# Low halves of a kernel's wide weights: formed by ScalarE and an accumulating DMA in place of a GpSimd subtraction

## The chip, the cores and the metric

The kernel runs on one core of a Trainium2 chip. The metric is the device time of one execution in microseconds (us). Engines are named as in the profile: PE is TensorE's matmul, PEld its weight load, DVE is VectorE, ACT is ScalarE, POOL is GpSimd, SP is SyncE, which here only starts DMAs.

## What is computed

Three layers on a batch of 2 sequences of 768 tokens, all in float32. First comes retention attention with 8 heads of 64, then a mixing layer whose weights are multiplied from both sides, then a gated feed-forward layer. Cut to what the change touches:

```python
x = attention(q, k, v)                              # [2, 768, 512]
theta = x @ w_theta
zr, zi = x * cos(theta), x * sin(theta)
u = x + (w_tok_r @ zr + w_tok_i @ zi)               # "mix": 768x768 weights over tokens
x = u + max(u @ w_ch, 0)                            # "ch":  512x512
h = gelu(x @ w_in);  u, v = split(h)                # "in_v", "in_u": 512x512 each
v = w_sg @ (norm(v) * g_ln) + b_sg                  # "sg":  768x768 over tokens
out = x + (u * v) @ w_out                           # "out": 512x512
```

## The kernel before

The matmuls that matter run in a reduced float32 format, named F32R in the code. To keep precision, each operand A is split into a high half, A rounded to that format, and a low half, A minus the high half. A product is then three matmuls: high by high, high by low and low by high (line 441).

**Two stages.** The first is a software pipeline over 12 chunks of 128 tokens (6 per sequence). In iteration i of line 496 PE does the scores and state of chunk i, transposes chunk i-2 (L404), adds the carried state (L381, function `carried`), computes theta of chunk i-2 (L417), and forms the outputs (L391). ACT moves the results out of PSUM: `store_x` writes `xh` (L539) and `x` (L540), `store_xn` writes `xn` (L548), `to_whole` rounds theta (L554, L556), `sine` and `cosine` follow. POOL scales q and k (`scale_q` L801, `scale_k` L813) and multiplies `zr = xn * cos` (`real`, L820). DVE masks scores, splits x and multiplies `zi`.

The second stage is ten wide phases one after the other on PE: mix, ch for both batches, then in_v and in_u for each batch, then sg and out for both. All their matmuls are on L442. A phase walks over k, the tiles of 128 rows of its contraction. For each k it goes through all its PSUM banks, 8 of 128x384 or, in in_v, 6 of 128x512, with three matmuls per bank; the last two k are taken together, bank by bank. Before a tile k, PE waits in `wait_tile` for two things: that DVE has finished the low half of the activation tile (semaphore `split_lo`), and, in the first batch alone, that the low half of weight tile k is there.

**Weights.** There are 34 wide weight tiles in the order in which they are needed: 12 of mix (128x768), 4 of ch, 8 of in, 6 of sg (128x768) and 4 of out (the others 128x512). SP loads each from DRAM into one of four slots of `stage` (`load_weight`, L313). ACT copies the slot into the high half, which rounds it (L597 in `split_weight`), and POOL subtracts the high half from the slot and writes the low half (L826), which ends in the semaphore `w_ready`. A slot may be loaded again when the low half of its tile is done. The first two mix tiles (PRE = 2) are split inside the attention loop, in iterations 3 and 4; the others follow behind it, since their space is used by the attention stage until then: tiles 2 and 3 wait for the last attention output, tile 4 and later (YDEAD = 4) for the last `zr` and `zi`. From there ACT alternates one split of an activation tile into `ring` (L581) with one weight tile. The sg and out tiles are split while ACT empties PSUM banks with a Gelu (L640) in in_u.

Each engine executes its own list in the order of the code, so an instruction that waits holds up all that stands behind it on the same engine.

```python
def wait_tile(k):                                    # PE, lines 446 to 449
    pe.wait_ge(split_lo, p.tile0 + k + 1)
    if p.b == 0:
        pe.wait_ge(w_ready, first[p.name] + k + 1)
...
for n in range(PRE, YDEAD):                          # POOL, lines 851 to 855
    split_weight(n)
real(NCH - 1)
for n in range(YDEAD, first["sg"]):
    split_weight(n)
```

Of the kernel before, what the change touches and what calls it, by code (L numbers as in the profile page):

```python
# [8 lines left out]
ALU = mybir.AluOpType  # L9
ACT = mybir.ActivationFunctionType  # L10
# [5 lines left out]
def build(nc, qT, kT, k, v, w_theta, w_tok_rT, w_tok_iT, w_ch, w_in, w_sgT, b_sg, w_out,  # L16
# [9 lines left out]
    DT = D // P  # L26
# [8 lines left out]
    EPS = 1e-6  # L35

    IN_SLOTS, STAGE, RING, AHEAD = 2, 4, 5, 3
    WARM, WARM_COLS = 5, 256

    ctx = ExitStack()  # L40
    with ctx:
# [10 lines left out]
        def at(name, shape, dt, offset):  # L52
            return nc.alloc_sbuf_tensor_at(name, shape, dt, offset=offset)
# [12 lines left out]
        stage = at("stage", [P, STAGE, S], F32, at_stage)  # L66
# [70 lines left out]
        def sem(name):  # L137
            sems[name] = ctx.enter_context(nc.semaphore(name))
            return sems[name]
# [35 lines left out]
        wtheta_hi_ready = sem("wtheta_hi_ready")  # L175
        wtheta_ready = sem("wtheta_ready")
        w_hi_ready = sem("w_hi_ready")
        w_ready = sem("w_ready")
        split_hi = sem("split_hi")
        split_lo = sem("split_lo")  # L180
        ring_used = sem("ring_used")
# [19 lines left out]
        weights, first = [], {}  # L201
# [67 lines left out]
        def end_of(name, b):  # L269
            p = next(p for p in phases if p.name == name and p.b == b)  # L270
            return p.full0 + p.n_banks
# [13 lines left out]
        def _(sp):  # L285
# [20 lines left out]
            def load_weight(n):  # L306
                slot = n % STAGE
                if n >= 2 * STAGE:
                    sp.wait_ge(w_ready, n - 2 * STAGE + 1)
                elif n >= STAGE:  # L310
                    sp.wait_ge(wtheta_ready, n - STAGE + 1)
                src = theta_tiles[n][0] if n < DT else weights[n - DT][1]
                sp.dma_start(stage[:, slot, 0:src.shape[1]], src).then_inc(stage_in[slot], 16)  # L313

            load_scores(0)
            for n in range(DT):
                load_weight(n)
# [9 lines left out]
            for n in range(DT + PRE, DT + len(weights)):  # L327
                load_weight(n)
# [10 lines left out]
        def _(pe):  # L339
# [81 lines left out]
            def wide(p):  # L421
# [24 lines left out]
                def wait_tile(k):  # L446
                    pe.wait_ge(split_lo, p.tile0 + k + 1)
                    if p.b == 0:
                        pe.wait_ge(w_ready, first[p.name] + k + 1)

                def wait_bank(n):
                    if n in p.before:
# [16 lines left out]
                for k in range(p.k - 2):  # L469
# [5 lines left out]
                    if p.frees:  # L475
                        mm.then_inc(ring_used, 1)

                wait_tile(p.k - 2)
                wait_tile(p.k - 1)
                for n in range(p.n_banks):  # L480
# [42 lines left out]
        def _(act):  # L523
# [59 lines left out]
            def split_weight(n):  # L583

                name, src, hi, lo = weights[n]
                slot = (n + DT) % STAGE
                act.wait_ge(stage_in[slot], 16 * ((n + DT) // STAGE + 1))
                if n == PRE:
                    act.wait_ge(y_done, NCH)
                if n == YDEAD:  # L590
                    act.wait_ge(zr_ready, NCH)
                    act.wait_ge(zi_ready, NCH)
                if n == first["in_v"]:
                    act.wait_ge(bank_full, end_of("mix", B - 1))
                if n == first["out"]:
                    act.wait_ge(bank_full, end_of("ch", B - 1))
                act.activation(hi, stage[:, slot, 0:src.shape[1]], ACT.Copy).then_inc(w_hi_ready, 1)  # L597

            for i in range(NCH + 2):
                if 1 <= i <= NCH:  # L600
# [23 lines left out]
            for p, until in zip(phases, split_until):  # L624
# [7 lines left out]
                if p.by == "act":  # L632
                    for n in range(p.n_banks):
                        act.wait_ge(bank_full, p.full0 + n + 1)
                        if p.name == "in_v":
                            dst, src = vg[:, p.b * CHUNKS + n, :], banks[n][:, :]
                        else:
                            t0 = p.b * S + n % 2 * HALF
                            dst, src = ug[:, n // 2, t0:t0 + HALF], banks[n][:, 0:HALF]
# [149 lines left out]
        def _(pool):  # L789
# [32 lines left out]
            def split_weight(n):  # L822

                name, src, hi, lo = weights[n]
                pool.wait_ge(w_hi_ready, n + 1)
                pool.tensor_tensor(lo, stage[:, (n + DT) % STAGE, 0:src.shape[1]], hi, ALU.subtract).then_inc(w_ready, 1)  # L826

            def norm_factors(b):
                s = slice(b * CHUNKS, (b + 1) * CHUNKS)
# [75 lines left out]
```

## Time and profile before

| what | value |
|---|---|
| median of 3 timed runs | 382.71 us (381.51 to 382.84) |
| the profiled execution's own time | 380.43 us |
| its span (first to last instruction) | 378.7 us |
| mean granted TensorE clock, of full speed | 0.995 |
| busy PE / PEld | 367.9 us (97%) / 343.7 us (91%) |
| busy DVE / ACT / POOL | 185.8 us (49%) / 131.8 us (35%) / 114.4 us (30%) |
| moved by DMA | 29.21 MB, mean 77 GB/s |

The span covers the instructions; the profiled execution's own time has 1.7 us more around them. Busy times of different engines overlap and don't add up. An engine's low share says nothing on its own of the moments at which another engine waits for it. In the rows further down a line number belongs to the kernel before; `<-` in square brackets names what ended an idle time.

### The profile page before, as it was taken

What the parts mean: (1) busy time and instruction counts of PE and PEld (TensorE: products, weight loads), DVE (VectorE), ACT (ScalarE), POOL (GpSimd) and SP (SyncE); (2) the same over time, 40 slices, a digit from 0 to 9 for tenths busy, and PEclk for the clock granted to TensorE, in tenths of its full rate; (3) what the DMA queues carried; (4) which work ended last, traced back from release to release, by engine and by line L of the source; (5) the groups of instructions that cost most, each with busy time, mean ns of one, the idle gap of its engine ahead of it and who ended that gap; (6) DMA issues with size and microseconds to landing.
All of it is one profiled execution on the core that took longest, in us unless ns stands there. A gap on an engine that the chain in (4) does not pass through costs nothing.

```text
span 378.7 us, 6029 instructions
## 1 busy us (share of the span) xinstructions
PE 367.9 (97%) x2490; PEld 343.7 (91%) x2490; DVE 185.8 (49%) x267; ACT 131.8 (35%) x213; POOL 114.4 (30%) x82
## 2 busy tenths in 40 slices
PE   6699999999999999999999999999999999999996
PEld 4577787878999999999999998898899999999996
DVE  3857885665597243111364551551360238267514
ACT  3156756667573301211141422455227211202100
POOL 4644985613899300000033510129015000000000
PEclk9899999999999999999999999999999999999999
DMA  8945363440244200000002220005000000000314
GB/s 283 392 159 190 115 224 113 166 143 0 85 151 128 85 29 0 0 2 0 2 28 85 84 83 2 0 2 166 28 2 0 2 0 0 3 1 2 130 37 166
DMA packets 15292, 29.21 MB, mean 77 GB/s; under 512 B 1824, under 2 KB 4000, under 8 KB 15264
## 3 DMA queue, kind: packets, MB, share of 16 engines
q1 hardware_dynamic: 14544, 27.92, 21.7%
q10 hardware_dynamic: 720, 0.89, 0.7%
q8 instruction: 20, 0.33, 0.3%
q14 instruction: 8, 0.07, 0.1%
HBM read 25.67 MB, written 3.15 MB: 76 GB/s over the span
## 4 chain that ended last, share of the span: by engine, by line
PE 90%; issue 3%; POOL 2%; DVE 2%; DMA 1%; ACT 1%; ACTq 0%; POOLq 0%
PE bank L442 55%; PE ypair L442 19%; PE bank L417 8%; PE ypair L391 2%; PE bank L350 2%; PE bank L404 1%; PE bank L365 1%; DMA table<-in_tables 1%; PE ypair L381 1%; DVE wtheta_lo L660 1%; POOL ks L813 1%; POOL qs L801 1%; POOL zr L820 0%; DVE am L679 0%; POOL cmask L840 0%
## 5 line engine op out<-in xcount | busy, mean ns | idle before, releaser
L442 PE MATMUL bank<-wtok,ring 128*128 128x384 f32 x432 | 78.6, 334 | 0.0
L442 PEld LDWEIGHTS bank<-wtok,ring 128*128 128x128 f32 x432 | 75.3, 188 | 0.1
L442 PE MATMUL bank<-wsg_hi,ring 128*128 128x384 f32 x144 | 38.3, 334 | 0.0
L826 POOL TENSOR_TENSOR win_lo<-stage,win_hi 128x512 fp32r<-128x512 f32 x8 | 13.2, 1661 | 74.6 <-ACT win_hi L597 74.6
L697 DVE TENSOR_TENSOR ring<-x,ring 128x768 fp32r<-128x768 f32 x16 | 16.7, 1048 | 31.3 <-ACT ring L581 31.3
L581 ACT ACTIVATE ring<-x 128x768 fp32r<-128x768 f32 x16 | 13.5, 846 | 46.3 <-PE bank L442 46.3
L442 PE MATMUL ypair<-wtok,ring 128*128 128x384 f32 x144 | 28.5, 334 | 0.0
L826 POOL TENSOR_TENSOR wtok<-stage,wtok 128x768 fp32r<-128x768 f32 x12 | 25.6, 2162 | 7.5 <-ACT wtok L597 7.5
L697 DVE TENSOR_TENSOR ring<-zi,ring 128x512 fp32r<-128x512 f32 x12 | 16.0, 1355 | 23.0 <-ACT ring L581 23.0
L442 PEld LDWEIGHTS bank<-wsg_hi,ring 128*128 128x128 f32 x144 | 26.1, 188 | 0.0
L442 PEld LDWEIGHTS ypair<-wtok,ring 128*128 128x128 f32 x144 | 25.3, 188 | 0.0
L442 PE MATMUL bank<-ring,win_hi 128*128 128x384 f32 x96 | 24.4, 334 | 0.0
L442 PE MATMUL bank<-ring,wch_hi 128*128 128x384 f32 x96 | 24.3, 334 | 0.0
L442 PE MATMUL bank<-ring,wout_hi 128*128 128x384 f32 x96 | 24.3, 334 | 0.0
L442 PE MATMUL bank<-wsg_lo,ring 128*128 128x384 f32 x72 | 24.0, 334 | 0.0
L820 POOL TENSOR_TENSOR zr<-xn,cos 128x512 f32<-128x512 f32 x12 | 17.4, 1453 | 21.0 <-ACT cos L571 21.0
L697 DVE TENSOR_TENSOR ring<-zr,ring 128x512 fp32r<-128x512 f32 x12 | 15.2, 1295 | 16.0 <-ACT ring L581 15.9
L801 POOL TENSOR_TENSOR qs<-q_in,qdec 128x512 f32<-128x512 f32 x12 | 16.9, 1409 | 15.1 <-PE ypair L391 9.7
L442 PE MATMUL bank<-win_hi,ring 128*128 128x512 f32 x64 | 20.7, 390 | 0.0
L417 PE MATMUL bank<-wtheta_hi,xh 128*128 128x512 f32 x48 | 20.0, 416 | 0.0
L697 DVE TENSOR_TENSOR ring<-vg,ring 128x512 fp32r<-128x512 f32 x12 | 8.0, 690 | 24.1 <-ACT ring L581 24.1
L417 PE MATMUL bank<-wtheta_lo,xh 128*128 128x512 f32 x48 | 18.8, 392 | 0.0
(108 smaller groups left out, 746.0 us busy)
## 6 DMA issues: line engine op xcount, KB each, us to landing
q_in<-in_qT SPq DMA_DIRECT2D x12, 256.0 KB, 3.8
kT_in<-in_kT SPq DMA_DIRECT2D x12, 256.0 KB, 4.0
outT<-x SPq DMA_DIRECT2D x16, 192.0 KB, 1.9
k_in<-in_k SPq DMA_DIRECT2D x11, 256.0 KB, 4.2
v_in<-in_v SPq DMA_DIRECT2D x11, 256.0 KB, 2.7
stage<-in_w_tok_rT SPq DMA_DIRECT2D x6, 384.0 KB, 4.9
stage<-in_w_tok_iT SPq DMA_DIRECT2D x6, 384.0 KB, 3.2
stage<-in_w_sgT SPq DMA_DIRECT2D x6, 384.0 KB, 2.9
```

What stands on the lines that cost most here:

```text
L350: mm = pe.matmul(banks[r][:, p * P:(p + 1) * P], kT_in[rs, slot, p * P:(p + 1) * P], qs[rs, i % 2, p, :], start=True, stop=True)
L365: mm = pe.matmul(bank_delta[r * HD:(r + 1) * HD, p * HD:(p + 1) * HD], ks[:, i % 2, h * HD:(h + 1) * HD], v_in[:, i % IN_SLOTS, h * HD:(h ...
L381: pe.matmul(ypair[o * HD:(o + 1) * HD, r, j * P:(j + 1) * P], st[rs, (i - 1) % CHUNKS % 2, p, :], qs[rs, i % 2, p, :], start=(j == 0), sto ...
L391: mm = pe.matmul(ypair[o * HD:(o + 1) * HD, r, j * P:(j + 1) * P], v_in[:, slot, h * HD:(h + 1) * HD], am[:, i % 2, r, 2 * j + o, :], star ...
L404: mm = pe.transpose(bank_xn[:, m * P:(m + 1) * P], x[:, m, i * P:(i + 1) * P], ident[:, :])
L417: mm = pe.matmul(bank_theta[i % 2][:, :], a, w[:, m, :], start=(m == 0 and n == 0), stop=(m == DT - 1 and n == 2))
L442: mm = pe.matmul(banks[n][:, 0:cols], still[a], move[w], start=(k == 0 and j == 0), stop=(k == p.k - 1 and j == 2))
L581: act.activation(ring[:, r % RING, 0, 0:src.shape[1]], src, ACT.Copy).then_inc(split_hi, 1)
L697: dve.tensor_tensor(ring[:, r % RING, 1, 0:n], src, ring[:, r % RING, 0, 0:n], ALU.subtract).then_inc(split_lo, 1)
L801: pool.tensor_tensor(qs[:, i % 2, :, :], q_in[:, slot, :].rearrange("p (m t) -> p m t", m=PAIRS), qdec[:, :, :], ALU.mult).then_inc(q_read ...
L820: pool.tensor_tensor(zr[:, i, :], xn[:, i % 2, :], cos[:, i % 2, :], ALU.mult).then_inc(zr_ready, 1)
L826: pool.tensor_tensor(lo, stage[:, (n + DT) % STAGE, 0:src.shape[1]], hi, ALU.subtract).then_inc(w_ready, 1)
```

## The change

ACT makes a second pass over the staged tile and writes it, with its sign turned and rounded as before, into the place of the low half. POOL then issues a DMA that reads the weight tile once more from DRAM and adds it to what stands there, so that the low half becomes the weight minus its high half. Four semaphores, `low_filled`, are used in turn, and POOL waits before the DMA of tile n until that of tile n-4 has landed. PE waits for the landing. A stage slot is free as soon as ACT has made its two passes.

```diff
+    LOWS = 4
...
-        w_ready = sem("w_ready")
+        low_filled = [sem(f"low_filled{n}") for n in range(LOWS)]
...
             def load_weight(n):
                 slot = n % STAGE
                 if n >= 2 * STAGE:
-                    sp.wait_ge(w_ready, n - 2 * STAGE + 1)
+                    sp.wait_ge(w_hi_ready, n - 2 * STAGE + 1)
...
                 def wait_tile(k):
                     pe.wait_ge(split_lo, p.tile0 + k + 1)
                     if p.b == 0:
-                        pe.wait_ge(w_ready, first[p.name] + k + 1)
+                        w = first[p.name] + k
+                        pe.wait_ge(low_filled[w % LOWS], 16 * (w // LOWS + 1))
...
-                act.activation(hi, stage[:, slot, 0:src.shape[1]], ACT.Copy).then_inc(w_hi_ready, 1)
+                act.activation(hi, stage[:, slot, 0:src.shape[1]], ACT.Copy)
+                act.activation(lo, stage[:, slot, 0:src.shape[1]], ACT.Copy, scale=-1.0).then_inc(w_hi_ready, 1)
...
                 name, src, hi, lo = weights[n]
                 pool.wait_ge(w_hi_ready, n + 1)
-                pool.tensor_tensor(lo, stage[:, (n + DT) % STAGE, 0:src.shape[1]], hi, ALU.subtract).then_inc(w_ready, 1)
+                if n >= LOWS:
+                    pool.wait_ge(low_filled[n % LOWS], 16 * (n // LOWS))
+                pool.dma_start(lo, src, accum_op=ALU.add).then_inc(low_filled[n % LOWS], 16)
```

How the order of the work moves shows at three places. The first is ACT in iteration 3 of the attention loop, where the first mix tile is split between `to_whole` and the next `store_x`. Before:

```order
L556 ACTIVATE whole<-whole 128x512
L597 ACTIVATE wtok<-stage 128x768
L539 ACTIVATE xh<-ypair 128x2x2x128
L540 ACTIVATE x<-ypair 128x2x2x128
L562 ACTIVATE sin<-frac 128x512
```

Changed (the lines of the changed file stand two lower here):

```order
L558 ACTIVATE whole<-whole 128x512
L599 ACTIVATE wtok<-stage 128x768
L600 ACTIVATE wtok<-stage 128x768
L541 ACTIVATE xh<-ypair 128x2x2x128
L542 ACTIVATE x<-ypair 128x2x2x128
L564 ACTIVATE sin<-frac 128x512
```

The two stores of x stand one 128x768 activation later; the same holds in iteration 4. The second place is ACT behind the attention loop, where mix tiles 2 and 3 are split ahead of the last sine and cosine. Before:

```order
L597 ACTIVATE wtok<-stage 128x768 x2
L562 ACTIVATE sin<-frac 128x512
L571 ACTIVATE cos<-size,half_pi 128x512
L581 ACTIVATE ring<-zr 128x512
L597 ACTIVATE wtok<-stage 128x768
```

Changed:

```order
L599 ACTIVATE wtok<-stage 128x768
L600 ACTIVATE wtok<-stage 128x768
L599 ACTIVATE wtok<-stage 128x768
L600 ACTIVATE wtok<-stage 128x768
L564 ACTIVATE sin<-frac 128x512
L573 ACTIVATE cos<-size,half_pi 128x512
L583 ACTIVATE ring<-zr 128x512
L599 ACTIVATE wtok<-stage 128x768
L600 ACTIVATE wtok<-stage 128x768
```

The last sine, the last cosine and the split of the third activation tile stand two activations later. The third place is POOL at the same point. Before:

```order
L820 TENSOR_TENSOR zr<-xn,cos 128x512 x4
L826 TENSOR_TENSOR wtok<-stage,wtok 128x768 x2
L820 TENSOR_TENSOR zr<-xn,cos 128x512
L826 TENSOR_TENSOR wtok<-stage,wtok 128x768 x8
L826 TENSOR_TENSOR wch_lo<-stage,wch_hi 128x512 x4
```

Changed:

```order
L823 TENSOR_TENSOR zr<-xn,cos 128x512 x4
L831 DMA wtok<-in_w_tok_rT 128x768 x2
L823 TENSOR_TENSOR zr<-xn,cos 128x512
L831 DMA wtok<-in_w_tok_rT 128x768 x2
L831 DMA wtok<-in_w_tok_iT 128x768 x6
L831 DMA wch_lo<-in_w_ch 128x512 x4
```

Each subtraction has become one DMA at the same place in POOL's list.

## Rows read from the trace of the kernel before

**Rows 1.** Busy time by stretch: from:to, length, each engine, clock, DMA share, GB/s.

```profile
33.00:45.00 12.00, 11.65 (x128) 9.13 (x126) 10.66 (x13) 7.58 (x15) 10.65 (x7) 1.00 0.54 176
45.00:93.40 48.40, 47.75 (x499) 37.73 (x498) 33.49 (x51) 31.93 (x57) 25.52 (x20) 1.00 0.37 126
93.40:139.00 45.60, 45.60 (x265) 45.60 (x264) 26.93 (x20) 20.29 (x32) 30.54 (x16) 1.00 0.31 99
```

**Rows 2.** Timeline of PE in the attention loop: start, us, engine, line, tiles.

```profile
35.04 0.67 PE L381 MATMUL ypair<-qs,st 64*64 64x128 f32 x16
...
38.59 1.09 PE L391 MATMUL ypair<-am,v_in 128*64 128x128 f32 x16
...
41.71 0.67 PE L381 MATMUL ypair<-qs,st 64*64 64x128 f32 x16 [0.35 <-ACT x L540]
...
82.23 0.67 PE L381 MATMUL ypair<-qs,st 64*64 64x128 f32 x16 [0.65 <-ACT x L540]
```

**Rows 3.** Timeline of ACT in iterations 3 and 4 of the loop.

```profile
33.00 0.83 ACT L597 ACTIVATE wtok<-stage 128x768 fp32r<-128x768 f32 x1
...
34.21 0.59 ACT L540 ACTIVATE x<-ypair 128x512 f32<-128x512 f32 x1
...
38.69 0.60 ACT L554 ACTIVATE whole<-bank 128x512 f32<-128x512 f32 x1
...
41.07 0.59 ACT L540 ACTIVATE x<-ypair 128x512 f32<-128x512 f32 x1
```

**Rows 4.** Timeline of ACT where the mix phase begins.

```profile
95.06 1.56 ACT L597 ACTIVATE wtok<-stage 128x768 fp32r<-128x768 f32 x2
...
97.66 0.62 ACT L581 ACTIVATE ring<-zr 128x512 fp32r<-128x512 f32 x1
102.08 0.85 ACT L597 ACTIVATE wtok<-stage 128x768 fp32r<-128x768 f32 x1 [3.81 <-POOL zr L820]
```

**Rows 5.** Timeline of POOL: the split of the first mix tile, in the loop.

```profile
33.90 1.82 POOL L826 TENSOR_TENSOR wtok<-stage,wtok 128x768 fp32r<-128x768 f32 x1 [5.50 <-ACT wtok L597]
```

**Rows 6.** The chain that ended last, in order of time, at the mix phase's start.

```profile
93.42 2.10 PE bank L442 x12
95.53 1.04 PE ypair L442 x6
...
99.69 1.04 PE ypair L442 x6
```

**Rows 7.** DMA issues: line, count, KB each, median us from issue to landing.

```profile
stage<-in_w_tok_iT SPq DMA_DIRECT2D x6, 384.0 KB, 3.2
stage<-in_w_sgT SPq DMA_DIRECT2D x6, 384.0 KB, 2.9
stage<-in_w_in SPq DMA_DIRECT2D x8, 256.0 KB, 2.5
```

**Rows 8.** Line L313, the stage loads: SP's issue (ns), and times to landing.

```profile
L313 SPq DMA_DIRECT2D stage<-in_w_tok_iT x6: 327/328/328, 98.1 to 111.7; - x6
...
DMA to landing us min/median/max: 2.4/3.0/6.5
```

**Rows 9.** Timeline of DVE: low halves of the third and of a later activation tile.

```profile
98.52 2.33 DVE L697 TENSOR_TENSOR ring<-zr,ring 128x512 fp32r<-128x512 f32 x1
...
127.43 0.69 DVE L697 TENSOR_TENSOR ring<-zr,ring 128x512 fp32r<-128x512 f32 x1 [3.47 <-ACT ring L581]
```

**Rows 10.** Timeline of POOL at the mix phase's start.

```profile
95.96 4.34 POOL L826 TENSOR_TENSOR wtok<-stage,wtok 128x768 fp32r<-128x768 f32 x2 [0.58 <-ACT wtok L597]
```

**Rows 11.** Timeline of ACT in in_u of the first batch.

```profile
252.35 0.49 ACT L640 ACTIVATE ug<-bank 128x384 f32<-128x384 f32 x1 [0.19 <-PE bank L442]
252.74 0.84 ACT L597 ACTIVATE wsg_hi<-stage 128x768 fp32r<-128x768 f32 x1
253.47 0.48 ACT L640 ACTIVATE ug<-bank 128x384 f32<-128x384 f32 x1
```

**Rows 12.** Timeline of PE in the in_v phase that follows.

```profile
262.65 0.61 PE L442 MATMUL ypair<-win_hi,ring 128*128 128x512 f32 x2
```

## The prediction

> **What bounds the kernel now.** I read the busy time by stretch first [rows 1]. From 45 us to the end of the first mix phase PE is busy in all but 0.65 us of 94.0, and in the 12 us before that in all but 0.35 us; in the mix phase it never stops, at full granted clock. So the kernel is bound by PE almost everywhere, and there is next to nothing that relief on another engine could give back. The timeline of PE [rows 2] says where those two stops lie: both are in front of L381, and both end with ACT's store of x. That is the thread to follow: ACT, not POOL, is the engine that PE waits for, and the change takes work from POOL and gives work to ACT. The second place to look at is the start of the mix phase, where weight tiles 2 to 11 are split just ahead of their use; there the question is not how busy an engine is but when each low half is there, and when PE asks for it.
>
> **What the relief of POOL is worth: nothing.** POOL loses 34 subtractions, 1.82 us for the first [rows 5], 4.34 us for two at the mix phase's start [rows 10]. None of them is what PE waits for: both stops name ACT [rows 2]. If both went away altogether, 0.35 + 0.65 = 1.0 us would be gained, and they can't, since ACT gets longer.
>
> **The second pass in the attention loop: +1.3 us.** Two 128x768 passes in a row take 1.56 us where one takes 0.83 [rows 3, 4], so each added pass costs ACT 0.73 us. In iteration 3 it stands ahead of both stores of x. Before, the store ends at 34.21 + 0.59 = 34.80 and PE starts L381 at 35.04 without a wait; the handover takes 0.05 us (41.07 + 0.59 = 41.66, PE at 41.71), so 0.19 us were to spare. PE now waits 0.73 - 0.19 = 0.54 us. In iteration 4 PE waits already, and the chain to that wait starts at PE itself: theta ends, L391 starts at 38.59, ACT's rounding follows at 38.69 [rows 3], then the weight tile, then the stores. The first delay moves that whole chain, and the second pass lengthens it by a full 0.73 us. PE has no later gap to win it back in: the 0.65 us stop at 82.23 hangs on the same order of ACT's work behind theta, so it moves along. Sum 0.54 + 0.73 = 1.27 us. Nearest bounds: 0.7 if only one of the two counts, 1.5 if both count in full.
>
> **The low half of mix tile 2: +0.8 us.** PE begins the mix phase at 93.42; one tile is 24 matmuls and takes 99.69 - 95.53 = 4.16 us [rows 6], so tile 2 is asked for at 93.42 + 8.32 = 101.74. Its two ACT passes start at 95.06 and end at 95.06 + 1.56 = 96.62 [rows 4]; both times move by the 1.27 us above, since ACT here follows PE's last theta. That leaves 5.1 us from POOL's go to the landing. The trace shows no DMA of POOL and none that accumulates, so I build its time from the plain loads of the same tile. A load of 384 KB lands 3.2 us after its issue [rows 7]. Reading the destination moves 384 KB more: 128 KB cost 2.9 - 2.5 = 0.4 us [rows 7], hence 1.2. POOL's issue takes the place of SP's 0.33 us [rows 8]; between that and the 1.82 us subtraction that it replaces [rows 5] I take 1.0, which adds 0.7. And the stage load of tile 6, which waited for POOL's low half of tile 2, now waits for ACT's second pass only, so it starts at the same moment and shares the queues: at most its own 1.2 us, of which I take 0.8. Sum 3.2 + 1.2 + 0.7 + 0.8 = 5.9 us, and a wait of 0.8 us. The ends: 2.9 us as the quickest plain load of this size, no wait; 6.5 us as the slowest landing [rows 8] with 1.2 and 1.5 on top, 9.2 us, a wait of 4.1 us.
>
> The Trainium skill, "DMA: Bandwidth & Descriptors", section "Anatomy of one DMA — SWDGE (gpsimd) path", fits a POOL-issued DMA by 2.0 us plus the bytes at 436 GB/s. For 384 KB that is 2.9 us, as in the row of the w_sg loads; with the data counted twice the estimate is 3.8 us, no wait, and the sum would stop at 1.3 us, which is the first rival.
>
> **What I cost at nothing, and its cover.** Tile 3: its passes end at 96.62 + 1.5 = 98.1, and with 5.9 us it is there at 104.0, asked for at 105.9. Tiles 4 to 11: tile 4 waits for the last zr. The last sine and cosine on ACT come 1.5 us later, but POOL is no longer in 4.3 us of subtractions then [rows 10], so I leave its start at 102.08 [rows 4]; two passes and 5.9 us give 109.5, asked for at 110.1 + 0.8. After that ACT needs 0.62 + 2 x 0.73 = 2.1 us for an activation tile and a weight tile, PE 4.16, so the lead grows. The third activation tile: ACT writes its high half 1.5 us later, at 99.2 instead of 97.66; DVE needed 2.33 us for its low half beside POOL's subtractions and ended at 100.85 [rows 9], a like one with POOL idle takes 0.69 us [rows 9]; beside the last zr I allow 1.5 us from 99.8, 101.3 against 101.74: a cover of 0.4 us. The ch and in weights have tens of us. The sg weights are split while ACT empties banks: a bank with one pass took 253.47 - 252.35 = 1.12 us [rows 11], with two 1.85, so bank 5 is emptied at 252.35 + 5 x 1.85 + 0.49 = 262.1, and PE's next use is at 262.65 + 0.23 = 262.9 [rows 12]: a cover of 0.8 us. If it went, PE would stop for the difference once. SP's loads all start earlier than before. Behind POOL's DMAs stand only the last zr and the norm factors; its new wait for the DMA four tiles back is long met at PE's pace.
>
> **Sum.** 1.3 + 0.8 = 2.1 us. On the profiled execution's 380.43 us that is 382.5; it ran 2.3 us below the median of the timed runs, so I put the same 2.1 us on the median: 382.7 + 2.1 = **384.8 us**. A measurement of this kernel can tell about 0.5% from no change, here 1.9 us.
>
> **Rivals.**
> - **The DMA lands in time: 384.0 us.** It decides at 5.1 us from go to landing. For it: plain loads of this size need 2.9 to 3.2 us [rows 7], and with the second read 4.4. Against it: an issue of unknown length and the stage load beside it. Only the 1.3 us of the loop stay, not slower by the measure above.
> - **The accumulating DMAs can't keep pace: 396 us.** Ten tiles have to come within the mix phase, and the last two are asked for together at 93.42 + 10 x 4.16 = 135.0. With the first there at 102.5 and one every p us, PE is short of 102.5 + 9p - 135.0; that passes 0.8 us from p = 3.7 on, and at p = 5 it is 12.5 us, so 382.7 + 1.3 + 12.5 = 396.5. Against it: by the rows 384 KB cost 1.2 us, twice that 2.4, and four are in flight. The Trainium skill, "Collectives: The Full Stack", section "The bandwidth ceiling: the fold count and why AG ≠ RS ≠ AR", says that the add in a DMA costs no time of its own and that the second source read halves the rate; by it this rival would fall, and no row here shows it.
> - **POOL's issue is dear: 388.8 us.** In the loop the DMA stands ahead of zr, which ACT's next store waits for. The subtraction ended at 35.72 [rows 5]; the DMA's go comes at 33.00 + 1.56 = 34.56, so an issue under 1.2 us is no loss. From about 2 us on each further us delays PE in both iterations and in mix tile 2 too. At 3 us: 1 + 1 in the loop and 2.0 more at tile 2, 2.1 + 4.0 = 6.1 us.
> - **Nothing is lost, or a stop goes: 381.7 to 382.7 us.** It would need ACT's second pass to be hidden, against both L381 rows; the most is the 1.0 us above.
>
> **How the numbers follow.** The forecast case (a wait of 0.3 to 3 us at tile 2) has 0.45, the landing in time 0.33, dear issue 0.10, lost pace 0.08, no loss 0.04. Same within 0.5%: the landing in time, the low end of the forecast case (0.06) and a part of the last, together 0.40. Faster by more: 0.03, since the rows hold only 1.0 us. Slower: 0.57. The range goes from 383.2, a little under the first rival, to 388.8, the dear issue and the slowest landing built above (1.3 + 4.1); it leaves out the lost pace and the gain.
>
> **What would show it.** In the profile after: L381 with waits for ACT of about 0.5 us and 1.1 us in iterations 4 and 5; a wait of PE of about 0.8 us at the first matmul of mix tile 2, for a POOL DMA, and none at tiles 3 to 11; landings of these DMAs near 6 us; no wait of PE in in_v. I am wrong if PE waits at mix tiles 3 to 11, if POOL's issues take over 2 us each, or if L381 starts as early as before.

## The result and the profile after

The kernel before took 382.68 us (median), the changed one 389.97 us (four runs, 385.33 to 392.04). The ratio is 1.012 [1.0078, 1.0161], or +4.6 us; of the change it counts 388.33 and 385.33 us alone and leaves out the two slowest as disturbed, one of them the profiled one, whose two main losses the repeat's profile shows again. The same changed kernel run again beside 13 runs of before on one chip gives 390.05 (389.12 to 391.72) against 381.68 us, a ratio of 1.0238 [1.018, 1.0297], or +8.4 us. I forecast 384.8 us, +2.1: slower is right, the size is less than half of either. The two executions that the ratio counts lie within my range (383.2 to 388.8), the other six of the eight above it.

The page's busy times, and the new DMA queue (packets, MB, share of 16 engines' span), of the changed kernel:

```profile
PE 371.4 (95%) x2490; PEld 346.6 (89%) x2490; DVE 171.8 (44%) x267; ACT 152.3 (39%) x247; POOL 80.0 (21%) x82
...
q0 software_dynamic: 4896, 11.27, 16.7%
```

POOL has lost its subtractions, ACT has gained 34 passes, and queue 0, which carries POOL's DMAs, is new. PE's own work is the same 2490 matmuls, so whatever was lost is PE standing still, or PE at a lower clock. The waits of PE (us in total, times, longest) tell where:

```profile
PE ypair L392 <- DVE am L682: 6.0, 3, 3.1
PE ypair L382 <- ACT x L542: 3.3, 3, 2.1
PE bank L443 <- DMA wtok<-in_w_tok_rT: 2.5, 1, 2.5
```

The lines are numbered one higher than in the kernel before: L382 is the old L381, L392 the old L391, L443 the old L442. The first row holds one wait of 3.1 us at the start of the loop, as before, and two new ones. I had expected the second row and the third; the first I had not. The timeline of PE in iterations 3 to 6 shows the four stops there, to set beside [rows 2], where the only stop up to 51 us is one of 0.35:

```profile
33.18 1.09 PE L392 MATMUL ypair<-am,v_in 128*64 128x128 f32 x16
37.03 0.67 PE L382 MATMUL ypair<-qs,st 64*64 64x128 f32 x16 [0.47 <-ACT x L542]
...
42.22 1.09 PE L392 MATMUL ypair<-am,v_in 128*64 128x128 f32 x16 [1.55 <-DVE am L682]
...
47.13 0.67 PE L382 MATMUL ypair<-qs,st 64*64 64x128 f32 x16 [2.14 <-ACT x L542]
...
52.17 1.09 PE L392 MATMUL ypair<-am,v_in 128*64 128x128 f32 x16 [1.40 <-DVE am L682]
...
58.24 0.99 PE L392 MATMUL ypair<-am,v_in 128*64 128x128 f32 x14
```

From the L392 at 33.18 to the one at 58.24 are 25.06 us. The same stretch before went from 31.73 to 51.37, 19.64 us: the loop loses 5.4 us. The 0.47 is my 0.54. The waits for `am` are new, and DVE's timeline shows what stands in front of `am`:

```profile
37.01 4.46 DVE L673 TENSOR_TENSOR xl<-x,xh 128x512 fp32r<-128x512 f32 x1 [0.91 <-ACT x L542]
41.40 0.68 DVE L682 TENSOR_TENSOR am<-bank,cmask 128x512 f32<-128x512 f32 x1
...
47.11 4.31 DVE L673 TENSOR_TENSOR xl<-x,xh 128x512 fp32r<-128x512 f32 x1 [1.15 <-ACT x L542]
```

A subtraction of two 128x512 tiles that took 1.45 us before takes 4.46. POOL's timeline beside it:

```profile
36.34 1.02 POOL L831 DMA_DIRECT2D wtok<-in_w_tok_rT  x1 [6.48 <-ACT wtok L600]
37.13 1.55 POOL L823 TENSOR_TENSOR zr<-xn,cos 128x512 f32<-128x512 f32 x1
38.38 1.55 POOL L804 TENSOR_TENSOR qs<-q_in,qdec 128x512 f32<-128x512 f32 x1
39.63 1.29 POOL L816 TENSOR_TENSOR ks<-k_in,table 128x512 f32<-128x512 f32 x1
```

`xl` is asked for at 37.01, behind the issue of the DMA and just before POOL's three multiplications. It ends at 41.47, which is 0.55 us after the last of them (39.63 + 1.29 = 40.92). So, as the experiments will show, DVE did not get to its work while POOL's run lasted. The late `am` makes PE wait at L392, and `size` and `cos` behind it make ACT's next stores late, hence the 2.14 at L382.

The second place is mix tile 2:

```profile
111.13 3.88 PE L443 MATMUL bank<-wtok,ring 128*128 128x384 f32 x12 [2.46 <-DMA wtok<-in_w_tok_rT]
```

PE waits 2.46 us instead of my 0.8, and the 12 matmuls behind the wait take 3.88 us where the first 12 of the phase took 2.27. The stretches of the changed kernel around this row (from:to, length, busy time of each engine, granted clock, DMA share, GB/s) show what stood beside it:

```profile
108.70:111.10 2.40, 0.00 (x0) 0.00 (x0) 0.69 (x1) 2.40 (x5) 0.88 (x1) 1.00 1.03 247
111.13:115.01 3.88, 3.88 (x13) 3.88 (x14) 1.39 (x2) 3.88 (x7) 1.72 (x2) 0.56 1.05 256
```

The DMA engines are full (1.03), and the granted clock behind the wait is 0.56 of full speed, most of the stretch at the lower level of 1.2 GHz: 3.88 - 2.27 = 1.6 us more. This profiled execution took 391.6 us, 11.2 more than the profiled one of before. 5.4 in the loop, 2.5 and 1.6 at tile 2 are 9.5 of it; another 1.45 us were already there at the L392 of iteration 3 (33.18 against 31.73), ahead of anything that the change touches.

### The profile page after: what moved, and what is told of

It reads as the page before. It is cut to its first block, busy times and chain, and to the rows that moved or that the text cites. A ratio compares the mean times of both kernels' runs of the same rounds, so it can differ in the third digit from the quotient of the medians.

```text
span 389.9 us, 6093 instructions
## 1 busy us (share of the span) xinstructions
PE 371.4 (95%) x2490; PEld 346.6 (89%) x2490; DVE 171.8 (44%) x267; ACT 152.3 (39%) x247; POOL 80.0 (21%) x82
## 3 DMA queue, kind: packets, MB, share of 16 engines
q0 software_dynamic: 4896, 11.27, 16.7%
## 4 chain that ended last, share of the span: by engine, by line
PE 84%; issue 6%; DMA 3%; DVE 2%; POOL 2%; ACT 2%; ACTq 0%; POOLq 0%; DVEq 0%
PE bank L443 52%; PE ypair L443 18%; PE bank L418 6%; PE ypair L392 2%; PE bank L351 2%; DMA wtok<-in_w_tok_rT 2%; PE bank L366 1%; PE bank L405 1%; DMA table<-in_tables 1%; PE ypair L382 1%; DVE wtheta_lo L663 1%; POOL ks L816 1%; POOL qs L804 1%; DVE am L682 1%; ACT whole L556 0%
## 5 line engine op out<-in xcount | busy, mean ns | idle before, releaser
L443 PE MATMUL bank<-wtok,ring 128*128 128x384 f32 x432 | 80.4, 339 | 2.5 <-DMA wtok<-in_w_tok_rT 2.5
L443 PEld LDWEIGHTS bank<-wtok,ring 128*128 128x128 f32 x432 | 76.7, 191 | 2.8 <-DVE ring L700 2.7
L443 PE MATMUL bank<-wsg_hi,ring 128*128 128x384 f32 x144 | 38.3, 334 | 0.0
L700 DVE TENSOR_TENSOR ring<-x,ring 128x768 fp32r<-128x768 f32 x16 | 15.2, 957 | 35.1 <-ACT ring L583 35.1
L443 PE MATMUL ypair<-wtok,ring 128*128 128x384 f32 x144 | 28.5, 334 | 0.0
L443 PEld LDWEIGHTS bank<-wsg_hi,ring 128*128 128x128 f32 x144 | 26.1, 188 | 0.0
L443 PEld LDWEIGHTS ypair<-wtok,ring 128*128 128x128 f32 x144 | 25.4, 188 | 0.0
L700 DVE TENSOR_TENSOR ring<-zi,ring 128x512 fp32r<-128x512 f32 x12 | 8.3, 693 | 37.4 <-ACT ring L583 37.4
L443 PE MATMUL bank<-ring,win_hi 128*128 128x384 f32 x96 | 24.4, 334 | 0.0
L443 PE MATMUL bank<-ring,wch_hi 128*128 128x384 f32 x96 | 24.3, 334 | 0.0
L443 PE MATMUL bank<-ring,wout_hi 128*128 128x384 f32 x96 | 24.3, 334 | 0.0
L443 PE MATMUL bank<-wsg_lo,ring 128*128 128x384 f32 x72 | 24.0, 334 | 0.0
L831 POOL DMA_DIRECT2D win_lo<-in_w_in x8 | 6.9, 858 | 80.7 <-ACT win_lo L600 80.7
L823 POOL TENSOR_TENSOR zr<-xn,cos 128x512 f32<-128x512 f32 x12 | 16.2, 1350 | 24.6 <-ACT cos L573 24.6
L443 PE MATMUL bank<-win_hi,ring 128*128 128x512 f32 x64 | 20.7, 390 | 0.0
L804 POOL TENSOR_TENSOR qs<-q_in,qdec 128x512 f32<-128x512 f32 x12 | 16.7, 1396 | 16.7 <-PE ypair L392 11.4
L392 PEld LDWEIGHTS ypair<-am,v_in 128*64 128x64 f32 x192 | 11.1, 144 | 9.9 <-issue 9.9
L392 PE MATMUL ypair<-am,v_in 128*64 128x128 f32 x192 | 14.0, 290 | 6.0 <-DVE am L682 6.0
L673 DVE TENSOR_TENSOR xl<-x,xh 128x512 fp32r<-128x512 f32 x12 | 18.3, 1522 | 2.8 <-ACT x L542 2.8
L583 ACT ACTIVATE ring<-vg 128x512 fp32r<-128x512 f32 x12 | 7.3, 629 | 30.5 <-PE bank L443 30.5
```

The lines of the kernel that those rows point to most:

```text
L392: mm = pe.matmul(ypair[o * HD:(o + 1) * HD, r, j * P:(j + 1) * P], v_in[:, slot, h * HD:(h + 1) * HD], am[:, i % 2, r, 2 * j + o, :], star ...
L443: mm = pe.matmul(banks[n][:, 0:cols], still[a], move[w], start=(k == 0 and j == 0), stop=(k == p.k - 1 and j == 2))
L583: act.activation(ring[:, r % RING, 0, 0:src.shape[1]], src, ACT.Copy).then_inc(split_hi, 1)
L673: dve.tensor_tensor(lo, xT, hi, ALU.subtract).then_inc(xl_ready, 1)
L700: dve.tensor_tensor(ring[:, r % RING, 1, 0:n], src, ring[:, r % RING, 0, 0:n], ALU.subtract).then_inc(split_lo, 1)
L804: pool.tensor_tensor(qs[:, i % 2, :, :], q_in[:, slot, :].rearrange("p (m t) -> p m t", m=PAIRS), qdec[:, :, :], ALU.mult).then_inc(q_read ...
```

## The experiments

The expectations use letters. Theory A is the prediction's own sum: a second ACT pass in the loop, a short wait at tile 2. Theory B is the loop: DVE's `xl` kept waiting by POOL's run of multiplications, because of the DMA issue ahead of them (B1) or because the run is merely later, or unbroken (B2). Theory C is mix tile 2: the low half lands late because stage loads share the DMA engines. Theory D is a cost of the DMAs or the second passes elsewhere. Each expectation says in numbers what its letter means for that run.

**The change again.** No edit; run beside the kernel before on one chip.

> The changed kernel once more, for a second profile and more times. Theory A (the loss in the attention loop is ACT's second pass alone): PE waits only in front of L382, 0.5 and 1.1 us, and xl (L673) takes at most 1.5 us. Theory B (lock-out: zr, held back by the second pass and by the issue of the DMA, runs on POOL without a break with qs and ks, and DVE's two-input subtraction xl can't start before that run ends): xl takes over 4 us in iterations 4 and 5, PE waits some 3 us in front of L392 and 2 us more than before in front of L382, and a run is quick when these waits are short. In the mix phase both expect a wait for tile 2 of 1 to 3 us. Time 385 to 392 us.

390.05 us, ratio 1.0238 [1.018, 1.0297]. The loop takes 57.93 - 32.76 = 25.17 us, 5.53 more than before, with `xl` at 4.46 and 4.29 us. One of the two new waits for `am` is gone, but nothing is won by it: behind the stop of 2.13 us at L382 PE ran from 48.12 to 51.50 at a granted clock of 0.50, where it had stayed at 1.00 behind the stop of 2.14 us in the first profile. At tile 2:

```profile
111.30 2.35 PE L443 MATMUL bank<-wtok,ring 128*128 128x384 f32 x12 [2.94 <-DMA wtok<-in_w_tok_rT]
```

```profile
108.36:111.30 2.94, 0.00 (x1) 0.03 (x1) 0.69 (x1) 2.94 (x6) 1.05 (x2) 1.00 1.03 234
111.30:113.65 2.35, 2.35 (x13) 2.35 (x14) 0.96 (x2) 2.35 (x5) 1.23 (x2) 1.00 1.08 269
```

The wait is longer than in the first profile, yet the clock stays at 1.00. So the fall of the clock is not a fixed price of the wait. 5.53 + 2.94 = 8.5 us, and the medians differ by 8.4: two places hold the whole loss.

**The first two tiles by subtraction.** Mix tiles 0 and 1, the ones split in the loop, as in the kernel before; 32 low halves by DMA.

```diff
+                if n < SUB:
+                    pool.tensor_tensor(lo, stage[:, (n + DT) % STAGE, 0:src.shape[1]], hi, ALU.subtract).then_inc(w_ready, 1)
+                    return
```

(SUB is 2; ACT makes one pass for these tiles, SP and PE wait for `w_ready`.)

> Mix tiles 0 and 1, the two in the attention loop, as in the kernel before: one pass on ACT and a subtraction on POOL; the other 32 tiles as in the change. A and B both expect the loop as before (0.35 us in front of L382, no wait in front of L392, xl at most 1.5 us) and what is left is the mix phase: a wait of 1 to 3 us for tile 2, and 1.6 us more where TensorE's clock falls behind it: 384 to 387 us. If the time stays at that of the change, the loop was not where it goes.

386.18 us, 1.0129 [1.0057, 1.0202]. The loop stretch is 50.45 - 30.84 = 19.61 us: the loop's loss is gone. Tile 2 still waits, 3.14 us, with 3.68 us for the 12 matmuls behind. The next six take 1.44 instead of 1.20. 3.14 + 1.41 + 0.24 = 4.8 us; the medians differ by 4.5 us (386.18 - 381.68).

**The second pass alone.** The kernel before with ACT's second pass added; POOL subtracts as it did, over the second pass's result.

```diff
-                act.activation(hi, stage[:, slot, 0:src.shape[1]], ACT.Copy).then_inc(w_hi_ready, 1)
+                act.activation(hi, stage[:, slot, 0:src.shape[1]], ACT.Copy)
+                act.activation(lo, stage[:, slot, 0:src.shape[1]], ACT.Copy, scale=-1.0).then_inc(w_hi_ready, 1)
```

> The kernel before with ACT's second pass added for all 34 tiles (its result is overwritten) and POOL's subtractions kept; no accumulating DMA. A: L382 waits 0.5 and 1.1 us in iterations 4 and 5, nothing else, +1.3 us, 384.0 us. B, if the lateness of zr alone makes the lock-out: xl over 3 us and 4 to 5 us lost in the loop, 387 us. B, if it takes the DMA's issue on POOL in front of zr: as A, 384.0 us.

384.31 us, 1.0076 [1.0045, 1.0106]. The timeline of PE (the waits and the two ends of the stretch):

```profile
30.47 1.09 PE L391 MATMUL ypair<-am,v_in 128*64 128x128 f32 x16
34.33 0.67 PE L381 MATMUL ypair<-qs,st 64*64 64x128 f32 x16 [0.47 <-ACT x L540]
...
41.82 0.67 PE L381 MATMUL ypair<-qs,st 64*64 64x128 f32 x16 [1.16 <-ACT x L540]
...
51.44 1.09 PE L391 MATMUL ypair<-am,v_in 128*64 128x128 f32 x16
...
102.75 2.35 PE L442 MATMUL bank<-wtok,ring 128*128 128x384 f32 x12 [0.88 <-DVE ring L698]
```

The stretch is 20.97 us, 1.33 more than before, by the two waits of my sum. POOL's run and `xl` here, by the timelines of POOL and of DVE:

```profile
33.38 1.81 POOL L827 TENSOR_TENSOR wtok<-stage,wtok 128x768 fp32r<-128x768 f32 x1 [6.24 <-ACT wtok L598]
35.15 1.74 POOL L821 TENSOR_TENSOR zr<-xn,cos 128x512 f32<-128x512 f32 x1
```

```profile
34.31 1.43 DVE L671 TENSOR_TENSOR xl<-x,xh 128x512 fp32r<-128x512 f32 x1 [0.91 <-ACT x L540]
```

Here too POOL is busy without a gap, and as late as the second pass makes it, yet `xl` gets in where POOL goes from its subtraction to `zr` (35.15) and ends at 35.74. Lateness alone does not keep `xl` out: B2 falls. The last PE row is a stop at the low half of the third activation tile, for which I had allowed a cover of 0.4 us in the change. It belongs to this run: POOL's two subtractions still stand in front here, DVE's `zi` takes 2.26 us beside them, and the low half ends at 102.70, 0.83 us after PE asked (102.75 - 0.88 = 101.87).

**The DMA behind `zr`.** POOL issues the two DMAs of the loop one iteration later, after `zr`.

```diff
-                if 3 <= i < 3 + PRE:
-                    split_weight(i - 3)
                 if i >= 3:
                     real(i - 3)
+                if 4 <= i < 4 + PRE:
+                    split_weight(i - 4)
```

> The change with POOL's two DMAs in the loop one iteration later and behind zr, so that zr waits neither for the second pass nor for the issue. B: xl back under 1.6 us, no wait in front of L392, L382 waits for ACT's second pass alone (0.5 and 1.1 us): the loop loses 1.3 us instead of 5.4; with 1 to 3 us for mix tile 2 that is 385 to 387 us. If xl still takes over 3 us, the lock-out has another cause than the place of the DMA.

387.86 us, 1.015 [1.0066, 1.0234]. L392 no longer waits, L382 waits 0.47 and 1.08, and the stretch is 54.17 - 33.24 = 20.93 us, 1.29 more than before. DVE's timeline shows `xl` short again:

```profile
37.08 0.69 DVE L673 TENSOR_TENSOR xl<-x,xh 128x512 fp32r<-128x512 f32 x1 [0.91 <-ACT x L542]
```

All of the loop's surplus over my term hangs on where the DMA stands. Tile 2 waits 2.45 us and then takes 3.56 for 12 matmuls, at a granted clock of 0.60, and 1.58 instead of 1.20 for the next six.

**`zr` as late as in the change, with no DMA ahead.** POOL waits for the second pass at the DMA's old place, and issues the DMA behind `zr`.

```diff
                 if 3 <= i < 3 + PRE:
-                    split_weight(i - 3)
+                    pool.wait_ge(w_hi_ready, i - 2)
                 if i >= 3:
                     real(i - 3)
+                if 4 <= i < 4 + PRE:
+                    split_weight(i - 4)
```

> The change, but in the loop zr waits on POOL for ACT's second pass as in the change while the DMA itself is issued one iteration later, behind zr: so zr, qs and ks run as late and as close together as in the change, with no DMA issue in front of them. B1 (it is the issue of the DMA in front that makes POOL's next instructions run into each other, the next beginning 0.3 us before the one ahead ends, so that DVE never gets its second input): xl back under 1.6 us, L392 without a wait, loop loss about 1.3 us. B2 (any unbroken run of POOL's two-input instructions locks DVE out, whatever stands in front): xl over 3 us and a loop loss near 5.5 us. The mix phase as in the change, so 385 to 388 us by B1, 389 to 391 us by B2.

The times spread widely (381.63 to 391.12, median 387.67), and the ratio, 1.009 [1.0029, 1.0151], says little; the traces say more. In the two iterations of the change `xl` takes 0.89 us, although POOL's three multiplications begin only when ACT's second pass is done: it is asked for at 36.97, while `zr` runs, and gets in where `zr` gives way to `qs`:

```profile
36.97 0.89 DVE L673 TENSOR_TENSOR xl<-x,xh 128x512 fp32r<-128x512 f32 x1 [0.91 <-ACT x L542]
```

But where the second DMA now stands, one iteration later, it is held up again, by the timelines of POOL and DVE:

```profile
50.34 0.87 POOL L831 DMA_DIRECT2D wtok<-in_w_tok_rT  x1
50.95 1.59 POOL L804 TENSOR_TENSOR qs<-q_in,qdec 128x512 f32<-128x512 f32 x1
52.21 1.33 POOL L816 TENSOR_TENSOR ks<-k_in,table 128x512 f32<-128x512 f32 x1
```

```profile
51.43 2.67 DVE L673 TENSOR_TENSOR xl<-x,xh 128x512 fp32r<-128x512 f32 x1
```

It ends at 54.10, again 0.55 us behind the end of POOL's run (53.54). The lock-out follows the DMA issue to its new place, and PE waits 0.61 us for `am` there; the loop stretch is 54.85 - 33.14 = 21.71 us, 2.07 more than before. So it is the issue, as B1 has it; B1's reason for it (records that overlap by 0.3 us) falls with the plain copy below. The mix phase is as in the change, yet tile 2 hardly waits in this execution:

```profile
105.72 2.35 PE L443 MATMUL bank<-wtok,ring 128*128 128x384 f32 x12 [0.29 <-DMA wtok<-in_w_tok_rT]
```

**Breaks in POOL's run.** The order of the change; in the two iterations `qs` waits until `zr` is done, and `ks` until `qs` is.

```diff
+                    if 4 <= i < 4 + PRE:
+                        pool.wait_ge(zr_ready, i - 3)
                     scale_q(i + 1)
+                    if 4 <= i < 4 + PRE:
+                        pool.wait_ge(q_ready, i + 2)
                     scale_k(i + 1)
```

> The change with two breaks in POOL's run: in iterations 4 and 5 qs waits until zr is complete, and ks until qs is. B1 and B2: xl waits only for the first of them, under 2.2 us, no wait in front of L392; L382 as ACT's second pass makes it, so the loop loses 1.3 to 2 us instead of 5.5, and the time falls by 3.5 to 4 us to some 386 us. If xl still takes 4 us, it isn't the closed run that keeps DVE out but something that lasts as long as the DMA itself (its landing takes 6 us).

385.14 us, 1.0111 [1.0035, 1.0187]. The timelines of POOL and DVE in iteration 4:

```profile
35.38 1.01 POOL L831 DMA_DIRECT2D wtok<-in_w_tok_rT  x1 [6.48 <-ACT wtok L600]
36.17 1.54 POOL L823 TENSOR_TENSOR zr<-xn,cos 128x512 f32<-128x512 f32 x1
37.79 1.64 POOL L804 TENSOR_TENSOR qs<-q_in,qdec 128x512 f32<-128x512 f32 x1
```

```profile
36.06 2.21 DVE L673 TENSOR_TENSOR xl<-x,xh 128x512 fp32r<-128x512 f32 x1 [0.91 <-ACT x L542]
```

`zr` now ends at 37.71 and `qs` begins at 37.79. A break of 0.08 us lets `xl` in, and it ends at 38.27, 0.56 behind `zr`, not behind `ks`. The waits for `am` are gone; the loop loses 1.9 us instead of 5.5, by waits of 0.47 and 1.71 us at L382 (the old 0.35 off). Tile 2, with nothing changed there, again waits less than in the first four profiles of this DMA:

```profile
105.11 2.32 PE L443 MATMUL bank<-wtok,ring 128*128 128x384 f32 x12 [0.98 <-DMA wtok<-in_w_tok_rT]
```

**Stage loads held back.** The first two tiles by subtraction, and SP loads a stage slot again only when the low half of that slot's tile has landed, not when ACT's second pass is done.

```diff
-                    sp.wait_ge(*((w_ready, m + 1) if m < SUB else (w_hi_ready, m + 1)))
+                    sp.wait_ge(*((w_ready, m + 1) if m < SUB else (low_filled[(m - SUB) % LOWS], 16 * ((m - SUB) // LOWS + 1))))
```

> Mix tiles 0 and 1 subtracted (as in the run that left the loop unhurt), and SP loads a stage slot again only when the low half of its tile has landed, so that the loads of tiles 6 and 7 don't run beside the DMAs of tiles 2 and 3. Theory C (the landing of 7 to 8 us is the two stage loads and the two accumulating DMAs sharing the queues; alone one would take 0.9 us of issue, some 2 us fixed and 2.3 us of data): landing 5 to 6 us for tile 2, PE waits at most 1 us there: 382 to 384 us. Theory D (an accumulating DMA of this size takes that long by itself): the wait stays at 2.5 to 3 us and the time at 386 us. If tiles 4 and on now come too late, waits appear at them.

389.56 us, 1.0198 [1.0143, 1.0252], slower than its parent. At tile 2 PE waits 0.24 us, where the parent's profile has 3.14, and the median landing of mix tiles 2 to 5 (the issues of POOL, the median in us last) is

```profile
wtok<-in_w_tok_rT POOLq DMA_DIRECT2D x4, 384.0 KB, 5.9
```

That is what theory C asks for, but it does not decide. The parent ran on another chip; in the two runs before this one, on this chip, tile 2 waited 0.29 and 0.98 us with the loads beside it. From its issue its DMA took 4.9 us to land here, 5.0 and 5.7 in those two, and 7.2 to 7.8 in the four profiles with the long waits, so theory D, as this run has it, falls, and C stays open. In all of these the DMA engines were about as busy, at a share near 1.0, once the transfers ran.

PE's waits have a new first row, and the stretches show what it costs:

```profile
PE ypair L445 <- ACT ug L651: 7.0, 1, 7.0
```

```profile
264.50:271.50 7.00, 0.06 (x1) 0.00 (x0) 0.00 (x0) 2.00 (x4) 0.12 (x1) 0.64 0.90 229
271.50:276.00 4.50, 4.49 (x11) 3.52 (x12) 0.96 (x1) 2.91 (x5) 1.59 (x2) 0.50 0.80 148
```

The sg weights are split while ACT empties banks. With their loads later, ACT waits for the loads in in_u and PE for the banks in the in_v phase behind it, and PE's clock is down after the wait. That phase took 287.00 - 260.96 = 26.0 us against 275.79 - 259.43 = 16.4 before: 7.0 us of wait and 2.7 of lower clock. Whatever it does for tile 2, holding the loads back costs more there.

**A plain copy in the place of the accumulating DMA.** The low halves then hold the whole weight; everything else is the change.

```diff
-                pool.dma_start(lo, src, accum_op=ALU.add).then_inc(low_filled[n % LOWS], 16)
+                pool.dma_start(lo, src).then_inc(low_filled[n % LOWS], 16)
```

> The change with POOL's DMA copying instead of adding (the low halves then hold the whole weight, so the result isn't the reference's); issue, place and bytes from DRAM are the same, the second read is gone. Share of the DMA engines' time per MB on that queue: 0.78% of the span, as on SP's queue, against 1.5% in the change, if the second read is the whole difference. Landings shorter by 1.2 us or more, the wait at mix tile 2 at most 1.5 us. The loop: xl over 4 us as before, by both B1 and B2, since the issue stays in front of zr.

387.03 us, 1.0139 [1.0071, 1.0207]. Its queue and its issues:

```profile
q0 software_dynamic: 4896, 11.27, 9.3%
```

```profile
wtok<-in_w_tok_rT POOLq DMA_DIRECT2D x6, 384.0 KB, 4.3
```

The same bytes take 9.3% of the engines' span, not 16.7, and land in 4.3 us. Tile 2's DMA landed 3.9 us after its issue, sooner than any accumulating one (4.9 to 7.8), and PE does not wait. The loop still loses 57.99 - 33.49 - 19.64 = 4.9 us, and `xl` still takes 4.19 and 4.02; POOL's timeline and DVE's:

```profile
36.64 0.75 POOL L831 DMA_DIRECT2D wtok<-in_w_tok_rT  x1 [6.48 <-ACT wtok L600]
37.41 1.31 POOL L823 TENSOR_TENSOR zr<-xn,cos 128x512 f32<-128x512 f32 x1
38.65 1.31 POOL L804 TENSOR_TENSOR qs<-q_in,qdec 128x512 f32<-128x512 f32 x1
```

```profile
37.33 4.19 DVE L673 TENSOR_TENSOR xl<-x,xh 128x512 fp32r<-128x512 f32 x1 [0.91 <-ACT x L542]
```

So the two losses are apart: tile 2's wait hangs on the accumulation, with its read of the destination, the loop's on the mere issue on POOL.

**The first four tiles by subtraction.** As the first two tiles by subtraction above, with SUB = 4; the other 30 low halves by DMA.

> Mix tiles 0 to 3 are split as in the kernel before (one pass on ScalarE, a subtraction on GpSimd); the other 30 low halves are formed as in the change. If the whole loss sits in the loop's two tiles (theory B: +5.5 us) and in mix tile 2 (theory C: the wait of 2.5 to 3.1 us and the clock that may fall behind it), this kernel runs within 0.5% of the kernel before (381.7 us, at most 1 us more): no wait of PE L382 in the loop but those of 0.35 and 0.65 us, no wait at mix tile 2, none at tiles 3 to 11, and xl at 1.45 us. If the accumulating DMAs cost something of their own wherever they stand (queues, ScalarE's second passes in in_u, theory D), it stays 1 to 3 us above, with PE waits in ch, in_u or in_v. If relief of GpSimd were worth something, it would run under 381 us; I expect nothing from it.

381.69 us against 381.6, ratio 1.0 [0.9974, 1.0025]. In the loop and at tile 2, by the timelines of DVE and PE:

```profile
36.03 1.45 DVE L681 TENSOR_TENSOR xl<-x,xh 128x512 fp32r<-128x512 f32 x1 [0.18 <-ACT x L547]
```

```profile
42.91 0.67 PE L384 MATMUL ypair<-qs,st 64*64 64x128 f32 x16 [0.35 <-ACT x L547]
...
101.77 3.28 PE L445 MATMUL bank<-wtok,ring 128*128 128x384 f32 x18
```

The last row runs from tile 1 into tile 2 without a stop. No wait is left but the ones of before. Thirty of the 34 DMAs cost nothing and give nothing: D falls, and the relief of POOL is worth nothing even when it is had without the losses. No version ran faster than the kernel before.

The loss that the trace shows, in us. "Clock" is what the 18 matmuls behind tile 2's wait, or those of in_v, took longer; 0.1 also stands where the clock stayed at 1.00. "Profile" is what the profiled execution lost behind iteration 3's L391, ahead of which the change touches nothing: its span less the start of that row, against 378.7 - 31.73 = 346.97 before. "Medians" is the difference of the timed medians.

| kernel | loop | wait at tile 2 | wait in in_v | clock | sum | profile | medians |
|---|---|---|---|---|---|---|---|
| the change again | 5.5 | 2.9 | 0 | 0.1 | 8.5 | 8.8 | 8.4 |
| two subtracted | 0 | 3.1 | 0 | 1.7 | 4.8 | 5.0 | 4.5 |
| second pass alone | 1.3 | 0.9 | 0 | 0.1 | 2.3 | 2.6 | 2.6 |
| DMA behind zr | 1.3 | 2.5 | 0 | 1.7 | 5.4 | 5.6 | 6.2 |
| no DMA ahead of zr | 2.1 | 0.3 | 0 | 0.1 | 2.4 | 2.8 | 5.9 |
| breaks in the run | 1.9 | 1.0 | 0 | 0 | 2.9 | 3.1 | 3.4 |
| loads held back | 0 | 0.2 | 7.0 | 2.7 | 9.9 | 10.1 | 7.8 |
| plain copy | 4.9 | 0 | 0 | 0 | 4.9 | 4.8 | 5.3 |
| four subtracted | 0 | 0 | 0 | 0 | 0 | 0.4 | 0.1 |

The sums account for each profiled execution to 0.4 us. They need not meet the medians, since a profile is one execution: with no DMA ahead of `zr` the times spread over 9 us and the profiled one was the second quickest, with the loads held back it was the slowest.

## Why the prediction was right or wrong

**What bounds the kernel** was right: POOL lost 34 subtractions, and nothing came back. The last run shows it without the losses.

**The second pass in the loop, +1.3 us,** was right to a tenth: 1.33 us with the pass alone, 1.29 with the DMA out of the way, by waits of 0.47 and 1.08 to 1.16 against my 0.54 and 0.73 on top of the old 0.35.

**"What I cost at nothing" is the first step that failed:** the loop lost 5.5 us where I had 1.3. I put the DMA ahead of `zr`, checked that its issue would not make `zr` late (an issue under 1.2 us is no loss) and stopped there. The issue took 0.86 to 1.02 us, as I had taken it; the rival of the dear issue did not happen. What I had not priced is what POOL's next instructions do to DVE. The sign of it stood in [rows 9, 10]: a DVE subtraction of 0.69 us took 2.33 beside POOL's work. I used that row for a single tile, and not for `xl`, which stands on PE's path in each iteration. With the subtraction ahead, `xl` came in at POOL's first change of instruction; with a DMA issue ahead, it came in behind the last one. This was shown four ways: the issue moved (0.69 us), its lateness kept without it (0.89), a break of 0.08 us behind `zr` (2.21), and a DMA of another kind (4.19 and 4.02).

The Trainium skill, "SBUF — State Buffer", section "Who interferes with whom", has a rule that bears on it: a DVE instruction with two SBUF inputs contends with a GpSimd instruction that reads SBUF, the lock on their shared ports is exclusive, and "Issue order, not op shape, decides who blocks". The traces agree that DVE stands still while POOL works (`xl` ends 0.55 us after POOL's instruction), and go further: behind a DMA issue it stood still for three instructions in a row, 4.46 us.

**The low half of mix tile 2 is the second,** a term mis-sized: 0.8 us forecast, 2.45 to 3.14 in four profiles with the accumulating DMA at its place, the changed kernel's two among them. My bounds (0 to 4.1) held it. The budget was right: ACT's second pass ended at 102.70 + 0.83 = 103.53 and PE asked at 111.13 - 2.46 = 108.67, which is 5.14 us against my 5.1. The landing came 7.6 us after that go, where I summed 5.9. In two other profiles (`zr` late with no DMA ahead, and breaks) it came 5.4 and 6.1 us after the go, with the same code at this place, and there my sum was near. So the step that failed is one figure for a landing that spreads by 3 us. That the loads beside it, of which I took 0.8, make it late is likely but not shown: holding them back gave 0.24 us of wait on the chip on which 0.29 and 0.98 were had without that. What decides between an early and a late landing stays open. Behind the wait stood a cost that was in no term: the granted clock, which in three of the four profiles with a wait above 2.4 us went to 0.56 to 0.60 and cost 1.6 to 1.7 us, and in the fourth stayed at 1.00.

**The second read** was taken at 1.2 us on a plain landing of 3.2; with the loads beside it tile 2's DMA landed 3.9 us after its issue as a plain copy and 5.0 and 5.7 us accumulating, in the runs on the same chip, 1.1 to 1.8 us later. The rule that I cited in the rival of the lost pace, the Trainium skill's "Collectives: The Full Stack", section "The bandwidth ceiling: the fold count and why AG ≠ RS ≠ AR" (there for rings of cores: the add needs a second source read, and that halves the rate), agrees with the queues: 16.7% for 11.27 MB, against 9.3% for the plain copy, a factor of 1.8. The estimate of 3.8 us by the Trainium skill's "DMA: Bandwidth & Descriptors", section "Anatomy of one DMA — SWDGE (gpsimd) path", was too low for every accumulating landing at this place: 4.9 us at the least, and that with the loads held back.

**The other covers.** Tiles 3 to 11 did not wait, as I said, though landings there reached 10 us, and the rival of the lost pace did not happen. The third activation tile's cover of 0.4 us was there too. DVE's timeline of the changed kernel has its low half done at 108.06, 0.6 us before PE asked at 108.67:

```profile
106.69 1.37 DVE L700 TENSOR_TENSOR ring<-zr,ring 128x512 fp32r<-128x512 f32 x1 [0.44 <-ACT ring L583]
```

It needed the relief of POOL for that: with the second pass alone and the subtractions kept, PE waited 0.88 us. In in_v PE did not wait, but my cover of 0.8 us was nearly spent. ACT's timeline of the changed kernel, and PE's:

```profile
272.73 0.51 ACT L643 ACTIVATE ug<-ypair 128x384 f32<-128x384 f32 x1
```

```profile
273.36 0.39 PE L443 MATMUL ypair<-win_hi,ring 128*128 128x512 f32 x1
```

The bank was empty at 273.24 and used from 273.36: 0.1 us.

**The range** was too narrow above: six of the eight executions lie over it, 389.12 to 392.04 us. That two lie within it, of which no profile was taken, is luck, since the loop's loss had no term in the sum. Its rivals moved one term at a time, and here two came out high together.

## What to carry to other kernels

A DMA that takes the place of a computation on GpSimd does not leave that place empty: ask what the instructions behind it do to VectorE, and whether a two-input operation of VectorE stands on the critical path there. A transfer that must land within a budget is to be priced by the spread of its landings beside all that becomes free to run at the same moment, and not from the median of other transfers: here the same DMA at the same place landed 5.0 to 7.8 us after its issue. Where work ahead of a tight deadline can stay on an engine, change only the part with time to spare: thirty of these 34 replacements were free, and the first four made the whole loss.

## What the runs showed that I had not expected

- DVE's subtraction of two 128x512 tiles took 0.69 us without POOL beside it, 1.45 behind POOL's subtraction, and 4.02 to 4.46 when POOL ran three multiplications behind a DMA issue. In each case of the last kind it ended 0.55 to 0.56 us after POOL's last one.
- Behind the issue of an accumulating DMA each POOL record begins 0.3 us before the one ahead of it ends (37.13 + 1.55 against 38.38); behind a plain one it is 0.07 us, and `xl` is kept out all the same. So the overlap of the records is not the cause. Why a DMA issue closes POOL's run to DVE was not settled.
- POOL's issue takes 0.86 to 1.02 us for an accumulating DMA of 384 KB and 0.53 to 0.75 for a plain one.
- A stop of PE of 2.94 us left the granted clock at 1.00, and stops of 2.45 to 3.14 us in other executions were followed by 0.56 to 0.60. Of two stops in the loop, one of 2.14 us left it at 1.00 and one of 2.13 was followed by 0.50. So the length of the stop alone doesn't decide it; what does was not found.
- The accumulating DMA of mix tile 2 landed 7.2 to 7.8 us after its issue in four profiles and 5.0 and 5.7 us in two, with the same code at this place; three of the four ran on one chip and the two on another, and each profile is one execution.
